# Attention and experts on one core: q, k, v and w3 laid out ahead of the kernel, and w3 times w_out as three rounded products

## The chip, the cores and the metric

The kernel runs on one core of a Trainium2 chip. The metric is the device time of one execution in microseconds (us). The core has five engines with a queue each: TensorE (PE, matrix products), VectorE (DVE), ScalarE (ACT), GpSimd (POOL) and SyncE (SP, which here only issues transfers). They meet through semaphores.

## The reference

```python
# attention: batch 4, 8 heads, 576 tokens, head size 64, window of 128 tokens
scores = scale * q @ k.T
scores = where(0 <= i - j < 128, scores - slope[h] * (i - j), -1e9)
attn = softmax(scores); x = (attn @ v) as rows of 512, 2304 tokens
# experts: one of 8 for each token
logits = x @ w_gate + modality_bias[modality_id]
e = argmax(logits); gate = softmax(logits)[e]
x = gate * (relu(x @ w1[e]) @ w2[e])          # 512 -> 1024 -> 512
# gated product
out = ((x @ m_w1) * (x @ m_w2)) @ m_w3 @ m_wout   # 512 -> 1024 -> 1024 -> 512
```

All inputs and outputs are float32. The kernel multiplies m_w3 by m_wout once (1024x1024 by 1024x512) and uses the product, called w34.

## The kernel before

**Attention.** Two heads form a pair; there are 16 pairs (PAIRS), each with five tiles of 128 queries (QT, the last of 64). PE, DVE, ACT and POOL each run a function `pair` for every pair, in an order written out by hand, and hand tiles over to each other. For a tile PE multiplies q and k of both heads (`scores`), DVE adds the bias, negates and takes the extreme (`biased_scores`, sets neg_ready), ACT takes the exponential (`exp_tile`), PE transposes the probabilities (`transpose_prob`), DVE or ACT copies them out of PSUM (`evac_probT`), and PE multiplies them by v (`prob_v`). Once a pair is through, ACT copies the result (`evac_oT`), PE turns it into rows and multiplies by the gate weights (`rows_and_logits`), DVE normalises (`normalise`, sets normed), and POOL copies the rows into x_sb and stages the bias of the pair after the next (`stage_bias`). q and k come from memory as rows; PE transposes them in nine half tiles each (`transpose_rows`) and ACT copies them into qT and kT.

**Transfers of SP.** A pair of q, k or v is four transfers each (two heads, a large part and a tail). SP issues q, k and v of pairs 0 and 1 first, then small tables, then each pair's loads behind a semaphore. w_out (two transfers of 1 MB) and the first four chunks of w3 (0.5 MB each) are issued in one go ahead of v of pairs 14 and 15.

**The late product.** Behind the last pair PE makes w34 in eight chunks g of 128 rows. `late_transpose(g)` transposes chunk g of w3 in eight matmuls, ACT copies it out (`late_w3T_out`), `late_times_wout(g)` multiplies in eight float32 matmuls, and ACT copies the result (`late_rows_out`), which SP stores. Meanwhile DVE works out which expert each token has, the slot of each token (slots_ready), the number of experts (experts_ready) and the tables of steps (tables_ready); POOL scatters the rows of x into memory in sorted order (20 indirect transfers) and SP loads the first tiles. Behind experts_ready ACT issues the first expert's weights:

```python
            late_rows_out(0)
            late_w3T_out(2)
            act.wait_ge(lg_ready, PAIRS)
...
            act.wait_ge(experts_ready, 1)
...
            for g in range(1, FC - 4):
                late_rows_out(g)
                late_w3T_out(g + 2)
```

**Experts and the gated product.** They use rounded products: a matrix is split into a part rounded to fp32r (hi) and the rest (lo), and the helper `three` adds hi x hi, hi x lo and lo x hi. Their code isn't touched by the change.

Of the kernel before, what the change touches and what calls it, by code (L numbers as in the profile page):

```python
# [19 lines left out]
def attention_moe_kernel(nc, q, k, v, modality, w_gate, mod_bias, w1, w2, m_w1, m_w2, m_w3, m_wout, out):  # L20
# [4 lines left out]
    B, H, S, D = q.shape  # L25
# [21 lines left out]
    LATE_BUFS = 4  # L47
# [4 lines left out]
    LOADS = 4 * 16  # L52
    QK_LOADS = 8 * 16
# [51 lines left out]
    q_raw = [a(f"q_raw{j}", [P, QT, 2, D]) for j in range(2)]  # L105
    k_raw = [a(f"k_raw{j}", [P, QT, 2, D]) for j in range(2)]
# [4 lines left out]
    kT = [a(f"kT{j}", [P, S]) for j in range(2)]  # L111
# [12 lines left out]
    assert a.at <= R_ODD and a2.at <= R_STEP, (a.at - R_ODD, a2.at - R_STEP)  # L124
# [3 lines left out]
    late_w3 = [o(f"late_w3{j}", [P, F]) for j in range(LATE_BUFS)]  # L128
    late_w3T = [o(f"late_w3T{j}", [P, FC, P]) for j in range(2)]
# [3 lines left out]
    rel = o("rel", [P, 2 * P])  # L133
# [8 lines left out]
    assert o.at <= R_STAGE  # L142
# [44 lines left out]
    q_heads = q.rearrange("b h s d -> (b h) s d")  # L187
    k_heads = k.rearrange("b h s d -> (b h) s d")
    v_heads = v.rearrange("b h s d -> (b h) s d")
# [6 lines left out]
    w3_rows = m_w3.rearrange("(c p) g -> p c g", p=P)  # L196
# [8 lines left out]
    with ExitStack() as ctx:  # L205
# [3 lines left out]
        def sem(name):  # L209
# [11 lines left out]
        qT_psum, qT_ready, pads_set, kT_psum, kT_ready = map(  # L221
            sem, ("qT_psum", "qT_ready", "pads_set", "kT_psum", "kT_ready"))
        s_psum, neg_ready, prob_ready, probT_psum, pv_done = map(
            sem, ("s_psum", "neg_ready", "prob_ready", "probT_psum", "pv_done"))
        probT_by_act, probT_by_dve, tails_zeroed = map(sem, ("probT_by_act", "probT_by_dve", "tails_zeroed"))
# [9 lines left out]
        late_T_psum, late_T_ready, late_psum, late_ready = map(sem, ("late_T_psum", "late_T_ready", "late_psum", "late_ready"))  # L235
# [47 lines left out]
        def probT_landed(p, i):  # L283

            if i == 2:
                return probT_by_act, p + 1
            return probT_by_dve, p * 4 + (1, 2, 0, 3, 4)[i]

        o_tail = bank[7][:, 512 - TAIL:512]

        def late_T_bank(g, half):

            return bank[half if g == 0 else 6 - g % 2 * 2 + half]
# [9 lines left out]
        def _(sp):  # L303
            def load_head(dst, src, landed):
                sp.dma_start(dst[:, 0:QT - 1, :],
                             src[:, 0:(QT - 1) * P, :].rearrange("o (i p) d -> p (o i) d", p=P)).then_inc(landed, 16)
                sp.dma_start(dst[0:TAIL, QT - 1, :],
                             src[:, (QT - 1) * P:S, :].rearrange("o p d -> p (o d)")).then_inc(landed, 16)

            def load_qk(p, j):  # L310
                for raw, src in ((q_raw[j], q_heads), (k_raw[j], k_heads)):
                    for h in range(2):
                        load_head(raw[:, :, h, :], src[ds(p * 2 + h, 1), :, :], qk_ld[j])

            def load_v(p, j):
                for h in range(2):
                    load_head(v_sb[j][:, :, h, :], v_heads[ds(p * 2 + h, 1), :, :], v_ld[j])

            def load_wout(j):
                half = FC // 2  # L320
                sp.dma_start(wout_sb[:, j * half:(j + 1) * half, :], wout_rows[:, j * half:(j + 1) * half, :]).then_inc(wout_ld, 16)
# [15 lines left out]
            def load_late(g):  # L337
                sp.dma_start(late_w3[g % LATE_BUFS], w3_rows[:, g, :]).then_inc(late_ld[g % LATE_BUFS], 16)
# [11 lines left out]

            next_qk(2, 0)
# [8 lines left out]
            for g in range(LATE_BUFS):  # L360
                load_late(g)
# [1110 lines left out]
```

## Time and profile before

| | us |
|---|---|
| median of 3 runs (lowest to highest) | 801.46 (798.71 to 803.53) |
| profiled execution | 802.97 |
| its span, first to last instruction | 801.1 |
| busy: PE / DVE / ACT / POOL | 753.9 / 310.5 / 213.8 / 176.4 |

The attention ends at about 175 us of the span, the late product at 239, the experts and the gated product take the rest. A row of a timeline gives start, duration, engine, source line, operation, output and input, and in brackets the idle time before it with what ended it. Instructions that follow each other are merged (x8), and PE's records overlap, so the step from start to start is what counts there.

### The profile page before, as it was taken

Reading aid. Unit: us, or ns where it says so; the run is one execution under the profiler, and the core shown is the slowest. Engines: PE = TensorE matmul, PEld = TensorE weight load, DVE = VectorE, ACT = ScalarE, POOL = GpSimd, SP = SyncE. Lnnn points to the kernel's source line nnn. Section 1 sums busy time; section 2 is a strip of 40 time slices with the busy share of each in tenths; the row PEclk is TensorE's granted clock in tenths of the full one; section 3 lists DMA queues with packets and bytes.
Section 4 is the critical chain, followed back from the end, with each engine's and each line's share of the span. In section 5 each row is a group of like instructions: output and inputs, shape, how many; then the busy total and the mean of one; then the engine's idle time right before and its main releaser. Section 6 shows DMA issues by size and latency. Waiting matters only on the chain.

```text
span 801.1 us, 15289 instructions
## 1 busy us (share of the span) xinstructions
PE 753.9 (94%) x4824; PEld 619.7 (77%) x4825; DVE 310.5 (39%) x830; ACT 213.8 (27%) x587; POOL 176.4 (22%) x196
## 2 busy tenths in 40 slices
PE   3899999799998999999999987999999999999995
PEld 2566666564547888888888867989999899998994
DVE  2577777668116454445445541121111211112111
ACT  3588878641422200000001203212212121121120
POOL 6011111115620620000002605222212222222221
PEclk9899999979999999999999998999999999999998
DMA  4344444805854330000010523010020100200001
GB/s 91 84 105 97 95 97 103 257 28 179 309 153 161 121 132 26 13 26 17 23 26 16 181 83 104 1 65 14 1 79 1 66 13 0 79 0 26 14 0 40
DMA packets 80168, 58.60 MB, mean 73 GB/s; under 512 B 65408, under 2 KB 65408, under 8 KB 80128
## 3 DMA queue, kind: packets, MB, share of 16 engines
q1 hardware_dynamic: 71872, 33.91, 15.9%
q10 hardware_dynamic: 5344, 14.68, 5.4%
q0 software_dynamic: 2912, 9.48, 3.1%
q8 instruction: 25, 0.41, 0.2%
q14 instruction: 15, 0.12, 0.0%
HBM read 42.55 MB, written 11.57 MB: 68 GB/s over the span
## 4 chain that ended last, share of the span: by engine, by line
PE 88%; DVE 4%; issue 4%; SPq 3%; DVEq 0%; ACT 0%; DMA 0%; POOL 0%; POOLq 0%
PE bank2and L1252 5%; PE bank4and L1105 4%; PE bank4and L1107 4%; PE bank4and L1106 4%; PE bank0and L1410 4%; PE bank0and L1412 4%; PE bank0and L1411 4%; PE bank2and L1410 4%; PE bank2and L1412 4%; PE bank2and L1411 4%; PE bank0and L1105 4%; PE bank6and L1107 4%; PE bank6and L1105 4%; PE bank0and L1107 4%; PE bank0and L1106 4%; PE bank6and L1106 4%
## 5 line engine op out<-in xcount | busy, mean ns | idle before, releaser
L490 POOL TENSOR_TENSOR wall<-stage,wall 128x2048 fp32r<-128x2048 f32 (+1 forms) x10 | 46.0, 4608 | 225.6 <-ACT wall L697 155.3
L1082 DVE TENSOR_TENSOR ab_sb<-a_sb,bank2and 128x384 f32<-128x384 f32 x48 | 26.6, 554 | 175.3 <-PE bank2and L1412 175.3
L583 ACT ACTIVATE prob<-neg_s,neg_max 128x256 f32<-128x256 f32 (+2 forms) x160 | 74.4, 469 | 26.0 <-DVE neg_max L814 26.0
L513 POOL TENSOR_TENSOR abT_lo<-ab_sb,abT_hi 128x384 fp32r<-128x384 f32 x48 | 48.6, 1014 | 143.9 <-ACT abT_hi L722 143.9
L718 ACT ACTIVATE a_sb<-bank0and 128x384 f32<-128x384 f32 x48 | 23.6, 492 | 175.2 <-PE bank0and L1412 175.2
L1410 PE MATMUL bank0and<-yT_hi,wall 128*128 128x384 f32 x192 | 65.0, 338 | 1.5 <-DVE yT_lo L1073 1.5
L1412 PE MATMUL bank0and<-yT_hi,wall 128*128 128x384 f32 x192 | 64.8, 337 | 0.0
L1411 PE MATMUL bank0and<-yT_lo,wall 128*128 128x384 f32 x192 | 64.7, 337 | 0.0
L1412 PE MATMUL bank2and<-yT_hi,wall 128*128 128x384 f32 x192 | 64.1, 334 | 0.0
L1411 PE MATMUL bank2and<-yT_lo,wall 128*128 128x384 f32 x192 | 64.1, 334 | 0.0
L1410 PE MATMUL bank2and<-yT_hi,wall 128*128 128x384 f32 x192 | 64.1, 334 | 0.0
L1105 PE MATMUL bank4and<-wall,hT_hi 128*128 x152 | 60.8, 400 | 2.0 <-DVE hT_lo L1010 1.5
L1133 PE MATMUL bank0and<-kT,qT 64*128 64x256 f32 (+2 forms) x224 | 55.1, 424 | 7.7 <-DVE neg_max L814 5.4
L1105 PE MATMUL bank0and<-wall,sx_hi 128*128 x152 | 60.9, 401 | 0.7 <-DVE sx_lo L996 0.7
L1107 PE MATMUL bank4and<-wall,hT_lo 128*128 x152 | 59.5, 392 | 0.0
L1107 PE MATMUL bank0and<-wall,sx_lo 128*128 x152 | 59.4, 390 | 0.0
L1106 PE MATMUL bank4and<-wall,hT_hi 128*128 x152 | 59.3, 390 | 0.0
L1106 PE MATMUL bank0and<-wall,sx_hi 128*128 x152 | 59.2, 390 | 0.0
L1105 PE MATMUL bank6and<-wall,abT_hi 128*128 128x512 f32 x144 | 57.6, 400 | 0.0
L1107 PE MATMUL bank6and<-wall,abT_lo 128*128 128x512 f32 x144 | 56.3, 391 | 0.0
L1106 PE MATMUL bank6and<-wall,abT_hi 128*128 128x512 f32 x144 | 56.1, 389 | 0.0
L697 ACT ACTIVATE wall<-stage 128x2048 fp32r<-128x2048 f32 x4 | 7.7, 1917 | 166.2 <-PE bank4and L1107 150.8
(228 smaller groups left out, 1479.0 us busy)
## 6 DMA issues: line engine op xcount, KB each, us to landing
stage<-in_moe_w ACTq DMA_DIRECT2D x12, 1024.0 KB, 5.3
x_cur<-x_sorted SPq DMA_DIRECT2D x28, 256.0 KB, 2.7
q_raw<-in_q SPq DMA_DIRECT2D x32, 128.0 KB, 2.3
k_raw<-in_k SPq DMA_DIRECT2D x32, 128.0 KB, 2.3
v_sb<-in_v SPq DMA_DIRECT2D x32, 128.0 KB, 2.3
late_w<-in_moe_w SPq DMA_DIRECT2D x8, 512.0 KB, 10.2
y_cur<-y_sb SPq DMA_DIRECT2D x5, 768.0 KB, 3.6
wout_sb<-in_moe_w_out SPq DMA_DIRECT2D x2, 1024.0 KB, 7.0
```

The source lines that it names most:

```text
L490: return pool.tensor_tensor(wall[:, ds(lo_at, CH)], stage[j % 2], wall[:, ds(hi_at, CH)].bitcast(F32), ALU.subtract)
L513: pool.tensor_tensor(abT_lo[:, f, :], ab_sb[f % 2], abT_hi[:, f, :].bitcast(F32), ALU.subtract).then_inc(ab_lo_done, 1)
L583: act.activation(prob[u][0:rows, 0:nk], neg_s[u % 5][0:rows, 0:nk], ACT.Exp, scale=-1.0, bias=neg_max[0:rows, u:u + 1], accum_out=rowsum[j ...
L1082: dve.tensor_tensor(ab_sb[f % 2], a_sb[f % 2], bank[2 + f % 2][:, 0:BN], ALU.mult).then_inc(ab_ready, 1)
L1105: pe.matmul(dst, hi, whi, start=begin, stop=False)
L1106: pe.matmul(dst, hi, wlo, start=False, stop=False)
L1107: return pe.matmul(dst, lo, whi, start=False, stop=end)
L1133: ins = pe.matmul(score_bank(i, h)[:, 0:nk], qT[j][heads, i * P:(i + 1) * P], kT[j][heads, k0:k0 + nk], start=True, stop=True)
L1252: ins = pe.matmul(late_bank(g), late_w3T[g % 2][:, n, :], wout_sb[:, n, :], start=(n == 0), stop=(n == FC - 1))
L1410: pe.matmul(dst, wall[:, at:at + P], yT_hi[:, kc, :], start=(kc == 0), stop=False)
L1411: pe.matmul(dst, wall[:, at:at + P], yT_lo[:, kc, :], start=False, stop=False)
L1412: ins = pe.matmul(dst, wall[:, at + LO:at + LO + P], yT_hi[:, kc, :], start=False, stop=(kc == KC - 1))
```

## The change

1. On the host, numpy lays out q and k by channel (a pair is 128 channels x 640 tokens, padded with zeros), v by token tile, and w3 as transposed chunks. The kernel loads each with one transfer straight into qT, kT, v_sb and the buffers of w3; `transpose_rows`, `evac_qT`, `evac_kT`, `late_transpose` and `late_w3T_out` are gone, as are the memsets of the paddings and of xo.
2. The order within a pair is new on PE, DVE and ACT: the transposes of tile 3 and 4 and prob_v of the pair before move, ACT copies tile 3 of the transposed probabilities in place of tile 2, and `inverse_sums` is done earlier.
3. w34 is made with `three`, 24 rounded matmuls a chunk. The parts of chunks 0 and 1 of w3 are made by POOL in pairs 0 to 7, those of w_out by POOL in pairs 8 to 15 (one of eight in each pair); for chunks 2 to 7 ACT rounds (`late_high`) and DVE subtracts (`late_low`), the latter placed between parts of the routing.
4. SP issues two chunks of w3 ahead of the loads of pair 2, w_out in four transfers at pairs 3 to 6, chunk 2 of w3 at pair 7; there are three buffers for w3 in place of four.

```diff
-    LATE_BUFS = 4
+    LATE_BUFS = 3
+    EARLY = 2
+    WOUT_LOADS = 4
@@ sync
+            def load_pair(dst, src, p, landed):
+                sp.dma_start(dst, src[ds(p, 1), :, :].rearrange("o p c -> p (o c)")).then_inc(landed, 16)
             def next_qk(p, j):
-                sp.wait_ge(kT_psum, p - 1)
+                sp.wait_ge(s_psum, (p - 1) * QT)
...
+            for g in range(EARLY):
+                load_late(g)
             next_qk(2, 0)
             next_qk(3, 1)
-            with sp.Fori(0, PAIRS // 4 - 1) as it:
-                for n in range(4):
-                    p = it * 4 + (n + 2)
-                    next_v(p, n % 2)
-                    next_qk(p + 2, n % 2)
-            load_wout(0)
-            load_wout(1)
-            for g in range(LATE_BUFS):
-                load_late(g)
-            next_v(PAIRS - 2, 0)
-            next_v(PAIRS - 1, 1)
+            for p in range(2, PAIRS):
+                next_v(p, p % 2)
+                if p + 2 < PAIRS:
+                    next_qk(p + 2, p % 2)
+                if 3 <= p < 3 + WOUT_LOADS:
+                    load_wout(p - 3)
+                elif p == 3 + WOUT_LOADS:
+                    load_late(EARLY)
+            for g in range(EARLY):
+                sp.wait_ge(early_split, (g + 1) * FC // EARLY)
+                load_late(LATE_BUFS + g)
@@ gpsimd
-                for j in range(2):
-                    pool.memset(xo[j], 0.0)
...
+            def feed_pair(it, j):
+                pool.wait_ge(neg_ready, (it * 2 + j + 1) * UNITS)
+                stage_bias(((it + 1) % 2) * 2 + j, j)
...
+            def split_wout(n):
+                row, hi_row, lo_row = [t[:, ds(n, 1), :] for t in (wout_sb, wout_hi, wout_lo)]
+                pool.tensor_copy(hi_row, row).then_inc(wout_hi_done, 1)
+                pool.wait_ge(wout_hi_done, n + 1)
+                past_wait(pool)
+                pool.tensor_tensor(lo_row, row, hi_row.bitcast(F32), ALU.subtract).then_inc(wout_split, 1)
+
+            for g in range(EARLY):
+                pool.wait_ge(late_ld[g], 16)
+            with pool.Fori(0, FC // 2) as it:
+                for j in range(2):
+                    feed_pair(it, j)
+                    split_early_w3T(it * 2 + j)
+                    keep_rows(it, j)
+            pool.wait_ge(wout_ld, WOUT_LOADS * 16)
+            with pool.Fori(FC // 2, PAIRS // 2) as it:
+                for j in range(2):
+                    feed_pair(it, j)
+                    split_wout(it * 2 + (j - FC))
+                    keep_rows(it, j)
@@ scalar
             def pair(p, half, j, col, is_first, is_last):
                 exp_tile(p, j, 0)
-                if not is_last:
-                    evac_qT(p + 1, 1 - j)
                 exp_tile(p, j, 1)
-                if not is_last:
-                    evac_kT(p + 1, 1 - j, 3)
                 exp_tile(p, j, 2)
                 if not is_first:
                     evac_oT(p - 1)
-                evac_probT(p, 2)
                 exp_tile(p, j, 3)
                 exp_tile(p, j, 4)
+                evac_probT(p, 3)
...
+            def late_high(g):
+                act.wait_ge(late_ld[g % LATE_BUFS], (g // LATE_BUFS + 1) * 16)
+                act.wait_ge(o_rows_psum, PAIRS) if g == 2 else act.wait_ge(late_psum, g - 2)
+                act.activation(w3T_hi[g % 3], late_w3T[g % LATE_BUFS], ACT.Copy).then_inc(late_hi_done, 1)
...
             late_rows_out(0)
-            late_w3T_out(2)
+            late_high(3)
...
             for g in range(1, FC - 4):
                 late_rows_out(g)
-                late_w3T_out(g + 2)
+                late_high(g + 3)
@@ vector
+            def late_low(g):
+                dve.wait_ge(late_hi_done, g - 1)
+                dve.tensor_tensor(w3T_lo[g % 3], late_w3T[g % LATE_BUFS], w3T_hi[g % 3].bitcast(F32), ALU.subtract).then_inc(late_lo_done, 1)
...
+            late_low(2)
             dve.wait_ge(ranks_psum, 1)
...
             dve.tensor_copy(slot_idx.rearrange("p i b -> p (i b)"), slotf).then_inc(slots_ready, 1)
+            late_low(3)
...
             dve.tensor_copy(tab_count, count_f).then_inc(experts_ready, 1)
+            late_low(4)
@@ tensor
                 scores(p, j, 1)
                 if not is_first:
-                    transpose_prob(p - 1, 4)
+                    prob_v(p - 1, None, 1 - j, 3)
+                transpose_prob(p, 0, is_first)
                 scores(p, j, 2)
...
-                prob_v(p, this, j, 1, is_first)
-                if not is_last:
-                    pe.wait_ge(qT_ready, p + 2)
-                    pe.wait_ge(kT_ready, p + 2)
-                    scores(p + 1, 1 - j, 0)
+                transpose_prob(p, 3)
+                if not is_last:
+                    pe.wait_ge(qk_ld[1 - j], after * QK_LOADS)
+                    past_wait(pe)
+                    scores(p + 1, 1 - j, 0)
+                prob_v(p, this, j, 1, is_first)
                 prob_v(p, this, j, 2)
-                transpose_prob(p, 3)
+                transpose_prob(p, 4)
...
             def late_times_wout(g, chunks):
                 if chunks[0] == 0:
-                    pe.wait_ge(late_T_ready, 2 * g + 2)
-                    pe.wait_ge(late_ready, g - 1) if g >= 2 else pe.wait_ge(wout_ld, 32)
+                    if g < EARLY:
+                        pe.wait_ge(early_split, (g + 1) * FC // EARLY)
+                        pe.wait_ge(wout_split, FC)
+                    else:
+                        pe.wait_ge(late_lo_done, g - EARLY + 1)
+                        pe.wait_ge(late_ready, g - 1)
                 for n in chunks:
-                    ins = pe.matmul(late_bank(g), late_w3T[g % 2][:, n, :], wout_sb[:, n, :], start=(n == 0), stop=(n == FC - 1))
+                    part = slice(n * P, (n + 1) * P)
+                    ins = three(late_bank(g), w3T_hi[g % 3][:, part], w3T_lo[g % 3][:, part], wout_hi[:, n, :], wout_lo[:, n, :],
+                                n == 0, n == FC - 1)
...
-            transpose_prob(PAIRS - 1, QT - 1)
             prob_v(PAIRS - 1, None, 1, 3)
+            pe.wait_ge(normed, PAIRS)
             prob_v(PAIRS - 1, None, 1, 4)
-            late_transpose(0)
+            late_times_wout(0, range(0, 2))
             rows_and_logits(PAIRS - 1, HP - 1)
-            late_transpose(1)
-            late_times_wout(0, range(0, 5))
+            late_times_wout(0, range(2, 6))
             pe.wait_ge(onehot_ready, 1)
```

## Rows read from the trace of the kernel before

**Rows 1.** The page's section 4, the chain that ended last, by engine.

```profile
PE 88%; DVE 4%; issue 4%; SPq 3%; DVEq 0%; ACT 0%; DMA 0%; POOL 0%; POOLq 0%
```

**Rows 2.** Busy time by stage; last three: clock, DMA share, GB/s.

```profile
26.93:38.77 11.84, 10.88 (x122) 8.01 (x118) 6.22 (x29) 6.80 (x24) 0.06 (x1) 0.71 0.30 69
38.77:147.68 108.91, 101.03 (x1375) 71.58 (x1373) 82.58 (x349) 88.46 (x325) 15.27 (x25) 1.00 0.46 108
147.68:174.64 26.96, 21.49 (x224) 14.27 (x220) 15.04 (x62) 13.29 (x50) 3.82 (x6) 0.81 0.39 130
...
175.66:239.59 63.93, 63.78 (x213) 32.08 (x213) 25.75 (x90) 17.63 (x27) 28.25 (x22) 1.00 0.61 205
```

**Rows 3.** Timeline of PE, pairs 0 to 2.

```profile
14.33 0.77 PE L1113 MATMUL bank6and<-ident,q_raw 64*128 64x64 f32 x9 [2.55 <-DMA k_raw<-in_k]
...
23.59 0.80 PE L1133 MATMUL bank0and<-kT,qT 64*128 64x128 f32 x4
...
26.62 0.49 PE L1113 MATMUL bank6and<-ident,q_raw 64*128 64x64 f32 x9 [0.92 <-DMA k_raw<-in_k]
...
37.21 0.49 PE L1133 MATMUL bank0and<-kT,qT 64*128 64x128 f32 x4
```

**Rows 4.** Timeline of POOL, ACT and DVE, the first 12 us.

```profile
6.66 1.20 POOL L443 MEMSET xo<- 128x640 f32 x2
...
8.22 1.28 ACT L560 ACT_TABLE_LOAD   x1 [8.08 <-PE bank6and L1113]
...
11.97 0.29 DVE L814 CUSTOM_DVE_ANT_0 neg_s<-bank0and,pair_bias 128x128 f32<-128x128 f32 x1 [7.08 <-PE bank0and L1133]
```

**Rows 5.** Timeline of PE in pair 7.

```profile
84.03 0.47 PE L1113 MATMUL bank6and<-ident,q_raw 64*128 64x64 f32 x9
84.28 0.43 PE L1133 MATMUL bank0and<-kT,qT 64*128 64x256 f32 x1
...
89.44 0.47 PE L1113 MATMUL bank2and<-ident,prob 64*128 64x64 f32 x8 [0.28 <-DVE probT L770]
```

**Rows 6.** Timeline of SP's queue and of PE near pair 14.

```profile
143.31 2.07 SPq L338 DMA_DIRECT2D late_w<-in_moe_w  x4
...
158.33 1.12 PE L1165 MATMUL bank4and<-probT,v_sb 128*64 128x256 f32 x4 [3.84 <-issue]
```

**Rows 7.** Timeline of PE: a late chunk, and the first expert product.

```profile
193.43 1.04 PE L1243 MATMUL bank4and<-ident,late_w 128*128 128x128 f32 x8
194.31 7.03 PE L1252 MATMUL bank2and<-wout_sb,late_w3T 128*128 128x512 f32 x16
...
239.93 0.40 PE L1106 MATMUL bank0and<-wall,sx_hi 128*128 x1
...
244.96 0.39 PE L1107 MATMUL bank0and<-wall,sx_lo 128*128 x1
```

**Rows 8.** Timeline of DVE, ACT and POOL in the late stage.

```profile
182.11 0.30 DVE L885 COPY onehot_e<-onehot 128x160 f32<-128x160 f32 x1
...
185.83 0.17 DVE L902 CAST slot_idx<-slotf 128x20 uint32<-128x20 f32 x1
...
192.96 0.17 DVE L943 CAST tab_count<-count_f 128x4 int32<-128x4 f32 x1
...
212.97 2.29 DVE L975 TENSOR_TENSOR wall<-stage,wall 128x2048 fp32r<-128x2048 f32 x1 [13.60 <-ACT wall L631]
...
196.44 0.60 ACT L617 ACTIVATE late_out<-bank2and 128x512 f32<-128x512 f32 x1 [8.59 <-issue]
...
216.86 7.78 POOL L499 MEMSET y_sb<- 128x9216 f32 x1 [5.18 <-DMA x_sorted<-x_sb,slot_idx]
```

**Rows 9.** POOL's groups of instructions, shapes apart, from 16 us on.

```profile
L490 POOL TENSOR_TENSOR wall<-stage,wall 128x2048 fp32r<-128x2048 f32 x6 | 27.6, 4608 | 181.9 <-ACT wall L697 155.3 <-ACT wall L705 26.6
...
L478 POOL COPY x_sb<-xo 128x640 f32 x16 | 11.7, 730 | 135.0 <-DVE xo L790 135.0
L432 POOL COPY pair_bias<-bias 128x512 f32 x16 | 9.8, 612 | 8.3 <-DVE neg_max L814 8.3
```

More of the change, by code:

```diff
@@ L51, in attention_moe_kernel @@
     LIKELY = SURE + 4
-    LOADS = 4 * 16
-    QK_LOADS = 8 * 16
+    LOADS = 16
+    QK_LOADS = 2 * 16
     OW = D + E
@@ L110, in attention_moe_kernel @@
     qT = [a2(f"qT{j}", [P, QT * P]) for j in range(2)]
-    kT = [a(f"kT{j}", [P, S]) for j in range(2)]
+    kT = [a(f"kT{j}", [P, QT * P]) for j in range(2)]
     prob = [a(f"prob{j}", [P, 2 * P]) for j in range(UNITS)]
@@ L123, in attention_moe_kernel @@
     pair_bias = [a(f"pair_bias{j}", [P, 2, 2 * P]) for j in range(2)]
-    assert a.at <= R_ODD and a2.at <= R_STEP, (a.at - R_ODD, a2.at - R_STEP)
+    SPLIT_AT = R_EVEN + 3 * WE * 4
+    assert a.at <= SPLIT_AT, a.at - R_EVEN
+    early_hi = Region(SPLIT_AT)("early_hi", [P, EARLY * F], F32R)
+    early_lo = Region(SPLIT_AT + EARLY * F * 4)("early_lo", [P, EARLY * F], F32R)
+    third = Region(R_EVEN + WE * 4)
+    w3T_hi = [early_hi[:, 0:F], early_hi[:, F:2 * F], third("third_hi", [P, F], F32R)]
+    w3T_lo = [early_lo[:, 0:F], early_lo[:, F:2 * F], third("third_lo", [P, F], F32R)]
     o = Region(R_ODD)
     wout_sb = o("wout_sb", [P, FC, DM])
-    late_w3 = [o(f"late_w3{j}", [P, F]) for j in range(LATE_BUFS)]
-    late_w3T = [o(f"late_w3T{j}", [P, FC, P]) for j in range(2)]
+    landed_w3T = o("landed_w3T", [P, LATE_BUFS * F])
+    late_w3T = [landed_w3T[:, j * F:(j + 1) * F] for j in range(LATE_BUFS)]
+    wout_lo = Region(R_ODD)("wout_lo", [P, FC, DM], F32R)
+    wout_hi = o("wout_hi", [P, FC, DM], F32R)
     late_out = [o(f"late_out{j}", [P, DM]) for j in range(2)]
@@ L283, in probT_landed @@
         def probT_landed(p, i):
-            if i == 2:
+            if i == 3:
                 return probT_by_act, p + 1
-            return probT_by_dve, p * 4 + (1, 2, 0, 3, 4)[i]
+            return probT_by_dve, p * 4 + min(i, 3) + 1
         o_tail = bank[7][:, 512 - TAIL:512]
-        def late_T_bank(g, half):
-            return bank[half if g == 0 else 6 - g % 2 * 2 + half]
         def late_bank(g):
@@ L384, in _ @@
             load_x(1, 1)
-            for g in range(FC - LATE_BUFS, FC):
+            for g in range(FC - 2, FC):
                 store_late(g)
@@ L987, in _ @@
             dve.wait_ge(pair_bias_ready, PAIRS + 2)
-            first_expert_low(range(2))
+            late_low(6)
+            first_expert_low(range(1))
+            late_low(7)
+            first_expert_low(range(1, 2))
             def split_x(s):
@@ L1114, in half_transposes @@
                 return ins
-            def transpose_rows(raw, first_bank, done):
-                for i in range(QT):
-                    to = slice(i * HALF, (i + 1) * HALF)
-                    ins = half_transposes([bank[first_bank + g][:, to] for g in range(2)],
-                                          raw[:, i, :, :].rearrange("p h d -> p (h d)"), 2 if i < QT - 1 else 1)
-                ins.then_inc(done, 1)
             def scores(p, j, i):
```

186 lines of the change are left out of this document (66 added, 120 removed).

## The prediction

> **What bounds the kernel now.** I read the chain that ended last first [rows 1]: TensorE (PE) holds 88% of it, so the change is worth what it takes off PE's own order of work, plus the waits of PE that it removes, less those that it adds. Next came the busy time by stage [rows 2]. From the start of pair 2 to that of pair 14 twelve pairs take 108.91 us, 9.08 us each, at full clock. Pair 1 takes 11.84 us at clock 0.71. The last stretch of the attention takes 26.96 us at 0.81. From the last rows_and_logits (175.66) to the first expert product (239.59) PE is busy 63.78 of 63.93 us with the late product of w3 and w_out. Everything behind 239.59 (561.5 us) isn't touched; I carry it over unchanged, since its loads, stores and splits stand in the same order relative to the first expert product.
>
> Then I read the timelines of three places. At the start PE waits for loads [rows 3]; in a steady pair it has only short waits [rows 5]; and near pair 14 it waits 3.84 us for v, which stands in SP's queue behind 4 MB of w_out and w3 [rows 6]. PE has its two clock levels, 2.4 and 1.2 GHz: the four score matmuls of tile 0 take 0.80 us in pair 0 and 0.49 us at full clock [rows 3]. After the wait for v the clock falls, hence the mean of 0.81 of that stretch [rows 2].
>
> **The change part by part.**
>
> *Start, pair 0.* VectorE's (DVE's) first score tile began at 11.97 [rows 4], after 8 loads, 18 transposes and four copies. Now q and k are two loads, and tile 0 waits for POOL's `cleared` instead. POOL's clearing ended just after its memsets of xo (6.66 + 1.20, then two small ones); without them and two pads it ends about 6.7. Gain 5.3. The table load of ScalarE (ACT), 1.28 us [rows 4], used to run ahead of need in front of the first copy; now it stands between the first neg_max and the first exp: loss 1.3. PE's next scores stood behind the transposes of pair 1, which began at 14.33 after 2.55 us of waiting [rows 3], and now start 0.4 us after the first tile is negated: gain 2.4. The wait of 0.92 us at 26.62 for pair 2's loads goes, and so do the transposes around pair 0 (some 0.5 us per nine at the lower clock): 1.0 for two sets. Sum 5.3 - 1.3 + 2.4 + 0.9 + 1.0 = 8.3 us. POOL waits for the first two w3 chunks only after its constants, and SP issues them behind the small loads at about 11 us; the stalled POOL next owes the bias of pair 2, not wanted before some 26 us.
>
> *Pair 1.* Before: 11.84 us with a fall of the clock in it. PE won't have been dense before it now either, so the lower level may come in again: from 8.3 (never) to 11.8 (as before). I take 10.0, the middle: gain 1.8.
>
> *The steady pairs, 13 of them (2 to 14).* PE loses nine transposes of q and nine of k. The nine of q start at 84.03 and the scores behind them at 84.28 [rows 5], so 0.25 us, both sets 0.50 us. The pair holds two waits of 0.28 us for DVE, of which one is shown at 89.44. If nothing is hidden behind new waits the pair is 9.08 - 0.50 - 0.56 = 8.0 us; if both waits stay 8.6; if the relay PE, DVE, ACT, PE sets the pair whatever PE holds, 9.08. In the new order the third transpose still waits for exp of tile 2 and the fourth score for the third neg_max, but scores 1 to 3 have fewer transposes between them and the relay between two of them is 1.5 us, which PE's other work nearly fills. ACT loses four copies a pair (its 88.46 busy of 108.91 us had little room) and DVE (82.58) keeps its load. I take 8.3: gain 13 x 0.78 = 10.1 us; ends 5.7 (8.64) and 14 (8.0), and 0 for the relay.
>
> *POOL in these pairs.* It had two copies a pair, 0.61 us for 512 columns and 0.73 for 640 [rows 9]. It gains a rounding copy and a subtraction: at most 512 columns, 0.61 and, from 4.608 us for 2048 columns [rows 9], 1.15 to 1.3. So about 3.3 us of work in an 8.3 us pair. Its bias is due a whole pair later, so this costs nothing while it stays under the pair. The Trainium skill ("GPSIMD Engine Reference", 1. Specifications) speaks against this part: POOL shares its SBUF interfaces with VectorE, and the two contend when a DVE instruction has two SBUF inputs. In the rows of before such overlap is only brief; by the rule some DVE operations of the pair would lengthen, by the rows none does.
>
> *The jam before pair 14.* w_out now goes in four loads at pairs 3 to 6, two w3 chunks before the loop and one at pair 7, each behind the v and q/k that are due. The wait of 3.84 us goes, and with it the slow clock behind it. A mean of 0.81 over 26.96 us is (1 - 0.81) x 26.96 / 0.5 = 10.2 us at the lower level. Pair 1 had 6.9 by the same working and lost 11.84 - 9.08 = 2.8; by that share 10.2 would lose 4.1, and I take 2.9, since the relay's waits don't grow with the clock. Gain 3.9 + 2.9 = 6.8.
>
> *The last pair.* Product 0 needs the last of eight splits of w_out. POOL does it behind the copy of pair 14's rows and a bias copy: 0.7 + 0.6 + 0.6 + 1.3 us behind normalise(14), where PE is ready after about 1.3 and only then would go on. I count 1.3 us lost, after subtracting what PE still does; rows_and_logits of the last pair stands behind it and so does the whole routing. Ends 0 and 2.5.
>
> *The late product.* Before, a chunk of w3 is eight transposes (0.88 us, 193.43 to 194.31) and eight full-precision matmuls (7.03, less the 0.16 by which records overlap) [rows 7]: 7.75 us, eight of them 62.0. After, 24 rounded matmuls. The same helper starts 23 of them from 239.93 to 244.96 [rows 7], 22 steps, 0.2286 us apart: 5.49 us a chunk, 43.9 for eight. The record of one says 0.39, but they overlap; what counts is the step.
> Now the waits. Counted from the last rows_and_logits (R): the ranks need onehot_e, ready at 182.41 = R + 6.75 [rows 8]. Before, PE filled that time; now it has 1.25 + 4 x 0.686 = 4.0 us of work: 2.8 us idle. DVE's slot table comes at R + 10.3 before and carries late_low(2) in front now (1.2 us, half of the 2.29 for 2048 columns [rows 8]); late_low(3) follows it, so experts_ready moves from R + 17.5 (192.96 + 0.17) to E = R + 19.8. ACT waits for it before late_rows_out(1) (196.44 + 0.60, that is E + 3.9 = R + 23.7, behind two DMA issues), and product 3 needs that row out of its bank. Products 1 and 2 end at R + 19.8: PE is idle 4.0 us. That is the wait that takes the removed work's place. After it everything holds: low parts 4 to 7 come at about R + 26, 31, 35 and 38, each ahead of its product. x arrives: the scatter ended 31.0 us behind the slots (185.83 + 0.17 to 216.86), so R + 42.4, and 3.6 us later x, R + 46, while PE asks at R + 49.7.
> Sum: 1.25 + 2.75 + 2.8 + 0.65 (ranks) + 1.4 + 7 x 5.49 + 4.0 + 0.6 (transposes of x) = 51.9 us in place of 63.93. Gain 12.0.
> The 4.0 us of idle PE are as long as the wait for v that the clock fell behind, so I expect a fall here: about 6.7 us (pair 1's 6.9) at half speed, 3.3 lost. The Trainium skill ("TensorE: Matmul & The Clock Gate", HAM oscillation) has the same rule, that a PE idle between bursts starts the next at the lower clock; the trace agrees at 158.33. Gain left 8.7.
>
> **Sum.** 8.3 + 1.8 + 10.1 + 6.8 - 1.3 + 8.7 = 34.4 us. The profiled execution took 802.97 us (span 801.1), so 768.6; it lies 1.5 us above the median shown, so 767.
>
> **The rivals.**
> A, *quicker*: no fall of the clock in the late stage (3.3) and pairs of 8.0 us (3.9), perhaps a pair 1 at full clock (1.7): 758. For it: products 1 and 2 are dense before the idle. Against: the row at 158.33.
> B, *the relay sets the pair*: PE's gap closes with waits, 9.08 us a pair stays: 767 + 10 = 777. For it: ACT and DVE are each busy three quarters of the time and each score waits for the one before. Against: two waits of only 0.28 us a pair.
> C, *the three products don't step at 0.23 us*: their low parts or the reload of weights hold them at the 0.39 us of a record. Then a chunk is 24 x 0.39 = 9.4 us, longer than before's 7.75, the idle stretches vanish, and the late stage is some 77 in place of 55.2 us: 789. Against it are the 22 steps above, of the same form.
> D, *slower*: POOL becomes the bound. Its roundings and subtractions share a queue with the bias of the pair after next. It decides only from the point at which POOL's pair passes PE's 8.3 us; for the whole to lose, sixteen pairs would have to last 10.5 us and more, so the two new operations would have to take 9 us in place of 1.9: 805. The rows give no such price; only the shared interface speaks for it.
> E, *no gain at the loads*: 2560-byte rows in large loads meet w_out and jam elsewhere, so that 7 to 10 us of stall return: 776.
>
> **How the numbers follow.** Forecast 0.46 (own range 762 to 773), A 0.18, B 0.17, E 0.09, C 0.05, D 0.03, and 0.02 for a result within 0.5%, which is about what a measurement of this kernel can tell from no change. The range 755 to 780 takes in A, B and E. Faster 0.95, same 0.02, slower 0.03.
>
> **What would show it.** The first DVE score tile near 6.7 us; pair starts 8.3 us apart; no wait for v near pair 14 and the clock at full level through it; the last rows_and_logits near 150; in the late stage matmul starts 0.229 us apart, PE idle 2.8 us before the ranks and 4.0 us before product 3, then a lower clock for some us; the first expert product near 205. It is wrong if pairs keep 9 us, if the late stage is longer than 57 us, or if the part behind the first expert product changes from 561.5 us.

## The result and the profile after

The changed kernel takes 765.45 us (median of 4 runs, 761.16 to 766.70) against 801.49 us (4 runs, 798.71 to 803.53): ratio 0.9543, 95% interval 0.9496 to 0.9590. Forecast were 767 us and a range of 755 to 780. The profiled execution took 765.55 us with a span of 763.8.

The page's counts of the changed kernel, then the chain that ended last:

```profile
PE 721.1 (94%) x4536; PEld 612.6 (80%) x4537; DVE 322.8 (42%) x834; ACT 191.1 (25%) x513; POOL 201.4 (26%) x224
...
PE 87%; DVE 6%; issue 3%; ACT 1%; POOL 1%; DVEq 0%; ACTq 0%; POOLq 0%
```

SPq, 3% of the old chain [rows 1], is gone from it. PE still holds it. The same view by stage as [rows 2], cut at the same events (start of pair 1, of pair 2, of pair 14, last rows_and_logits, first expert product, end):

```profile
18.59:26.99 8.40, 7.92 (x99) 5.47 (x98) 6.50 (x26) 5.30 (x20) 0.73 (x1) 1.00 0.17 44
26.99:123.67 96.68, 89.95 (x1155) 62.45 (x1155) 85.45 (x352) 74.12 (x278) 32.10 (x49) 1.00 0.46 152
123.67:145.53 21.86, 18.69 (x214) 12.71 (x213) 17.15 (x61) 12.62 (x48) 9.21 (x12) 0.93 0.23 85
145.53:201.66 56.13, 49.97 (x216) 40.31 (x215) 32.88 (x95) 13.81 (x16) 31.34 (x22) 0.91 0.66 214
201.66:763.80 562.14, 544.22 (x2800) 485.59 (x2800) 172.29 (x264) 77.54 (x127) 115.46 (x94) 0.99 0.15 49
```

Against before, in us gained, the forecast's share beside it (its 10.1 for 13 pairs and 6.8 - 1.3 for the end are cut here at pair 14, 0.78 of it moved over):

| part | forecast | measured |
|---|---|---|
| start and pair 0 (26.93 to 18.59) | 8.3 | 8.3 |
| pair 1 (11.84 to 8.40) | 1.8 | 3.4 |
| pairs 2 to 13 (108.91 to 96.68) | 9.3 | 12.2 |
| pair 14 to the last rows_and_logits (27.98 to 21.86) | 6.3 | 6.1 |
| late stage (63.93 to 56.13) | 8.7 | 7.8 |
| the rest (561.5 to 562.1) | 0 | -0.6 |
| sum | 34.4 | 37.3 |

PE's timeline of the changed kernel: starts of tile 0's scores, the waits, and single matmuls of the three products.

```profile
5.08 0.80 PE L1133 MATMUL bank0and<-kT,qT 64*128 64x128 f32 x4 [5.08 <-DMA kT<-in_k]
...
24.10 1.23 PE L1185 MATMUL bank6and<-ident_wg,oT 64*128 64x72 f32 x20
...
128.49 1.23 PE L1185 MATMUL bank6and<-ident_wg,oT 64*128 64x72 f32 x20
...
142.71 0.76 PE L1113 MATMUL bank2and<-wout_hi,early_hi 128*128 128x512 f32 x1 [2.26 <-POOL wout_lo L491]
...
145.53 1.51 PE L1185 MATMUL bank6and<-ident_wg,oT 64*128 64x72 f32 x20
...
152.52 0.71 PE L1248 MATMUL bank0and<-onehot_e,upper 128*128 128x160 f32 x2 [2.51 <-DVE onehot_e L886]
...
160.02 0.39 PE L1115 MATMUL bank2and<-wout_hi,early_lo 128*128 128x512 f32 x1
...
166.82 0.39 PE L1115 MATMUL bank2and<-wout_hi,third_lo 128*128 128x512 f32 x1
...
170.55 0.76 PE L1113 MATMUL bank2and<-wout_hi,early_hi 128*128 128x512 f32 x1 [3.34 <-ACT late_out L623]
171.12 0.63 PE L1114 MATMUL bank2and<-wout_lo,early_hi 128*128 128x512 f32 x1
171.54 0.63 PE L1115 MATMUL bank2and<-wout_hi,early_lo 128*128 128x512 f32 x1
...
201.66 0.50 PE L1113 MATMUL bank0and<-wall,sx_hi 128*128 x1 [0.31 <-DVE sx_lo L1004]
```

Compare it with [rows 3] and [rows 7]. The wait for v near pair 14 is gone; three waits stand where there was solid work: 2.26 us for POOL's last split of w_out, 2.51 for onehot_e, 3.34 for ACT's late_rows_out(1), 8.1 us together. Forecast were 1.3, 2.8 and 4.0, also 8.1. Between the waits the matmuls of the three products are 0.227 us apart: from the one at 160.02, inside product 1, to 166.82, the last of product 2, are 30 steps. After them they are 0.42 us apart (171.12 to 171.54), PE's lower level.

The other engines at the three places:

```profile
6.98 0.29 DVE L816 CUSTOM_DVE_ANT_0 neg_s<-bank0and,pair_bias 128x128 f32<-128x128 f32 x1 [2.65 <-POOL zero L441]
...
7.38 1.28 ACT L596 ACT_TABLE_LOAD   x1 [7.25 <-DVE neg_max L816]
...
141.24 1.32 POOL L491 TENSOR_TENSOR wout_lo<-wout_sb,wout_hi  x1 [0.18 <-POOL wout_hi L488]
...
169.81 0.60 ACT L623 ACTIVATE late_out<-bank2and 128x512 f32<-128x512 f32 x1 [11.92 <-issue]
```

The first score tile is DVE's at 6.98 instead of 11.97 [rows 4], and ACT's table load now stands exposed in front of the first exp. late_rows_out(1) is through at 170.41, the last rows_and_logits + 24.9 (forecast + 23.7): its bank was full at about 161.6 (156.12, where product 1 begins, + 24 x 0.228), but ACT sat in its wait for the expert table.

### The profile page after: what moved, and what is told of

It is laid out like the page before. It is cut to its first block, busy times and chain, and to the rows that moved or that the text cites. A ratio compares the mean times of both kernels' runs of the same rounds, so it can differ in the third digit from the quotient of the medians.

```text
span 763.8 us, 14274 instructions
## 1 busy us (share of the span) xinstructions
PE 721.1 (94%) x4536; PEld 612.6 (80%) x4537; DVE 322.8 (42%) x834; ACT 191.1 (25%) x513; POOL 201.4 (26%) x224
## 4 chain that ended last, share of the span: by engine, by line
PE 87%; DVE 6%; issue 3%; ACT 1%; POOL 1%; DVEq 0%; ACTq 0%; POOLq 0%
PE bank4and L1113 5%; PE bank4and L1115 5%; PE bank4and L1114 5%; PE bank6and L1115 4%; PE bank6and L1113 4%; PE bank0and L1380 4%; PE bank6and L1114 4%; PE bank0and L1382 4%; PE bank0and L1381 4%; PE bank2and L1380 4%; PE bank2and L1381 4%; PE bank2and L1382 4%; PE bank0and L1113 4%; PE bank0and L1115 4%; PE bank0and L1114 4%
## 5 line engine op out<-in xcount | busy, mean ns | idle before, releaser
L1133 PE MATMUL bank0and<-kT,qT 64*128 64x256 f32 (+2 forms) x224 | 52.8, 399 | 5.4 <-DMA kT<-in_k 5.1
L1121 PEld LDWEIGHTS bank2and<-ident,prob 64*128 64x128 f32 x512 | 26.9, 145 | 31.3 <-issue 29.7
```

What stands on the lines that cost most here:

```text
L1121: ins = pe.transpose(dst[g], src[rows], ident[rows, rows])
L1133: ins = pe.matmul(score_bank(i, h)[:, 0:nk], qT[j][heads, i * P:(i + 1) * P], kT[j][heads, k0:k0 + nk], start=True, stop=True)
```

## The experiments

All ratios are to runs of the kernel before on the same chip. A second series of the unchanged changed kernel is the reference; it and the parts of the profile that repeat show how far a single execution moves.

**The changed kernel again.**

> The changed kernel as it is, for comparison on the same chip: 764 to 767 us.

764.81 us, ratio 0.9537 (0.9512 to 0.9562). Its profile has the same waits (2.26, 2.53, 3.33 us) and the same 8.03 us a pair, and puts the last rows_and_logits at 145.19.

**One part alone: inputs laid out by numpy, no rounded products.**

```
                 for n in chunks:
                     part = slice(n * P, (n + 1) * P)
-                    ins = three(late_bank(g), w3T_hi[g % 3][:, part], w3T_lo[g % 3][:, part], wout_hi[:, n, :], wout_lo[:, n, :],
-                                n == 0, n == FC - 1)
+                    ins = pe.matmul(late_bank(g), late_w3T[g % LATE_BUFS][:, part], wout_sb[:, n, :], start=(n == 0), stop=(n == FC - 1))
...
```

All splits on POOL, ACT and DVE are left out as well, product 0 is finished ahead of the ranks, and chunks 3 to 7 of w3 are each loaded once a product has freed a buffer; the loads of w_out and of the first three chunks stay where the change put them.

> The changed kernel with the late product back in full precision (w3 still comes transposed from the host; no splits on POOL, ACT or DVE; product 0 is finished ahead of the ranks). Theory: the three products save 8 x (6.87 - 5.49) = 11 us of matmul time, but the changed kernel pays 2.3 + 2.5 + 3.3 us of waits for the parts and some 5.6 us of low clock behind them, so leaving them out costs nothing: late stage 56 us as in the changed kernel, last rows_and_logits 3 to 4 us earlier, 759 to 763 us. Rival: the three products earn their 11 us, this kernel is 8 to 11 us slower than the changed one: 773 to 777 us.

762.48 us, 0.9500 (0.9477 to 0.9524): not slower than with the rounded products, by the medians 2 to 3 us quicker, though the intervals overlap. PE's timeline of this kernel:

```profile
128.82 1.24 PE L1163 MATMUL bank6and<-ident_wg,oT 64*128 64x72 f32 x20
...
142.64 1.34 PE L1163 MATMUL bank6and<-ident_wg,oT 64*128 64x72 f32 x20
...
164.35 27.70 PE L1206 MATMUL bank2and<-wout_sb,landed_w3T 128*128 128x512 f32 x64 [0.36 <-ACT late_out L611]
...
199.34 0.49 PE L1091 MATMUL bank0and<-wall,sx_hi 128*128 x1
```

Its late stage is 56.70 us, with no wait over 0.36 us. So 7.2 of the 7.8 us that the late stage gained (63.93 to 56.70) come without the rounded products, from w3 arriving transposed; the rounded products take about 11 us of PE's work out (8 x (8 x 0.859 - 24 x 0.228), the first from [rows 7]) and the waits and the clock take it back, 0.6 us being left. Ahead of that stage they cost the wait for POOL: 145.53 against 142.64.

**The change undone at one queue: v ahead of w_out and w3, in the kernel before.**

```
+            next_v(PAIRS - 2, 0)
+            next_v(PAIRS - 1, 1)
             load_wout(0)
...
-            next_v(PAIRS - 2, 0)
-            next_v(PAIRS - 1, 1)
```

> The kernel before with one edit: v of pairs 14 and 15 is issued ahead of w_out and w3. Theory: PE's wait of 3.84 us for v goes, and the low clock behind it: 6.8 us less than before, 794 to 796 us. Rival: the 4 MB then come too late for the late product, which waits instead: 798 us or more.

795.29 us, 0.9917 (0.9898 to 0.9935): 6.6 us by the medians, forecast 6.8. Busy time of this kernel over the place where the wait stood; the column after the engines is the clock:

```profile
158.00:160.00 2.00, 1.92 (x22) 1.09 (x20) 1.28 (x6) 1.64 (x7) 0.00 (x0) 1.00 0.94 324
160.00:170.00 10.00, 8.91 (x121) 7.26 (x118) 6.94 (x26) 4.93 (x15) 1.28 (x2) 1.00 0.94 359
```

PE has no wait of 1 us or more here from pair 2 to the end of the late product. One change of order removes the wait for v and the lower clock with it. In this profile the last rows_and_logits stands at 167.80, 7.9 us earlier than before.

**Which engine sets a pair?** 18 transposes of a constant are put back into each pair of the changed kernel on PE; in a second kernel four copies a pair on ACT (their results aren't used).

```
+                    if not is_last:
+                        past_wait(pe)
+                        idle_transposes()
                     prob_v(p - 1, None, 1 - j, 4)
```

> The changed kernel with 18 half transposes a pair put back on PE, in one place between the third score and prob_v of tile 4, for 14 pairs; their result isn't used, and the transfers and ACT's copies stay gone. Theory: PE sets the pair, which gets longer by the 0.5 us of the transposes, 8.0 to 8.5 us: 7 us more than the changed kernel, 772 us. Rival: the relay between the engines sets the pair and hides them: 765 to 767 us.

```
                 exp_tile(p, j, 0)
+                if not is_last:
+                    idle_copies(scratch[0])
                 exp_tile(p, j, 1)
+                if not is_last:
+                    idle_copies(scratch[1])
```

> The changed kernel with four copies a pair put back on ACT, of the sizes of those of qT and kT (512 and 64 columns, twice), in their old places behind exp of tiles 0 and 1; they read and write SBUF and nobody waits for them. Theory: PE sets the pair and ACT had room for them before (88.5 busy of 108.9 us with them), so they cost little: at most 0.2 us a pair, 765 to 768 us. Rival: half of the 1.05 us a pair that the change gained came from ACT's copies: 0.5 us a pair, 772 us.

772.38 us (0.9631, 0.9611 to 0.9651) and 767.53 us (0.9566, 0.9548 to 0.9584). rows_and_logits of the first pair and the thirteenth behind it, first in the kernel with PE's work, then in that with ACT's:

```profile
23.99 1.23 PE L1185 MATMUL bank6and<-ident_wg,oT 64*128 64x72 f32 x20
...
134.85 1.24 PE L1185 MATMUL bank6and<-ident_wg,oT 64*128 64x72 f32 x20
```

```profile
26.16 1.24 PE L1194 MATMUL bank6and<-ident_wg,oT 64*128 64x72 f32 x20
...
132.78 1.26 PE L1194 MATMUL bank6and<-ident_wg,oT 64*128 64x72 f32 x20
```

(134.85 - 23.99) / 13 = 8.53 us and 8.20, against (128.49 - 24.10) / 13 = 8.03 in the changed kernel. 0.50 us of PE work costs 0.50 us, all of it; four copies on ACT cost 0.17. PE sets the pair; ACT, whose busy time the copies raised by about 1.1 us a pair, is near, not the bound. DVE, which is busy 85.45 of 96.68 us and for which PE still waits in most pairs, wasn't varied. Pairs without any split on POOL take (128.82 - 24.45) / 13 = 8.03 too.

**The wait for POOL: the splits of w_out moved ahead within POOL's pairs.**

```
+                feed_pair(it, 0)
                 for j in range(2):
-                    feed_pair(it, j)
                     split_wout(it * 2 + (j - FC))
-                    keep_rows(it, j)
+                keep_rows(it, 0)
+                feed_pair(it, 1)
+                keep_rows(it, 1)
```

> The changed kernel with both w_out splits of two pairs made in the first of them, so that the last is ready in pair 14. Theory: the 2.26 us wait of product 0 goes, and 1.2 us of low clock in its first six matmuls; the last rows_and_logits and all behind it come 3.4 us earlier: 762 us. Rival: POOL with 3.8 us of splits in one pair holds up the bias or DVE, and the pairs get longer by as much: 765 us or more.

760.58 us, 0.9477 (0.9454 to 0.9501): 4.8 us less than the second series by the ratios (0.0060 x 801), 4.2 by the medians. PE's timeline of this kernel:

```profile
136.35 1.23 PE L1187 MATMUL bank6and<-ident_wg,oT 64*128 64x72 f32 x20
...
140.39 0.50 PE L1115 MATMUL bank2and<-wout_hi,early_hi 128*128 128x512 f32 x1
...
141.99 1.34 PE L1187 MATMUL bank6and<-ident_wg,oT 64*128 64x72 f32 x20
```

The last two rows_and_logits are 5.64 us apart, against 9.20 in the changed kernel (136.33 to 145.53) and 7.91 in its second series (137.28 to 145.19). The second series has the same wait of 2.26 us, but its clock didn't fall behind it. So the wait costs 2.27 us, and the lower clock 1.29 more in those executions where it comes.

**The wait for the ranks: all of product 0 and a quarter of product 1 ahead of it.**

```
-            late_times_wout(0, range(2, 6))
+            late_times_wout(0, range(2, FC))
+            late_times_wout(1, range(0, 2))
             pe.wait_ge(onehot_ready, 1)
...
-            late_times_wout(0, range(6, FC))
-            for g in range(1, FC - 1):
+            late_times_wout(1, range(2, FC))
+            for g in range(2, FC - 1):
```

> The changed kernel with product 0 finished and product 1 begun ahead of the ranks, so that PE has no idle there. Theory: the wait only moves. ACT reaches late_rows_out(1) at a time that DVE's chain sets, so product 3 starts when it did, and its wait grows from 3.3 to some 7 us: 765 us, no change. Rival: 2.5 us of wait and 1.5 us of low clock are saved: 761 us.

762.73 us, 0.9517 (0.9490 to 0.9545), which can't be told from the reference's 0.9537. In the profile the 2.51 us are gone and came back at product 3:

```profile
168.87 0.76 PE L1113 MATMUL bank2and<-wout_hi,early_hi 128*128 128x512 f32 x1 [6.72 <-ACT late_out L623]
```

3.34 became 6.72. Product 3 still waits for the same row on ACT and begins only 1.1 us earlier, counted from the last rows_and_logits (23.9 us behind it for 25.0). The late stage is 53.79 us (144.98 to 198.77) in place of 56.13, with one fall of the clock fewer.

**The wait for ACT: late_rows_out(1) ahead of ACT's wait for the expert table.**

```
             late_rows_out(0)
             late_high(3)
+            late_rows_out(1)
+            late_high(4)
...
-            for g in range(1, FC - 4):
+            for g in range(2, FC - 4):
```

> The changed kernel with late_rows_out(1) and late_high(4) ahead of ACT's wait for experts_ready. Theory: product 3's wait of 3.34 us goes and with it the low clock behind it (2.8 us): 6 us less than the changed kernel, 759 to 760 us. Rival: the wait is set by DVE's low part 4 or by the transfer of the chunk, and stays: 765 us.

765.30 us, 0.9541 (0.9516 to 0.9565): no gain, and the expectation missed. The wait at product 3 is gone, and the late stage takes 49.51 us (147.72 to 197.23), 6.6 less. It was given back at the third tile of x; PE's timeline, then SP's queue of this kernel:

```profile
214.33 0.66 PE L1267 MATMUL bank4and<-ident,x_cur 128*128 128x128 f32 x4 [2.55 <-DMA x_cur<-x_sorted]
```

```profile
209.23 1.73 SPq L379 DMA_DIRECT2D x_cur<-x_sorted  x2
```

SP issues that load behind the store of late chunk 7, which waits for ACT's late_rows_out(7) at 206.81, behind weight loads. PE came early and met a queue that hadn't moved. Of the 6.6 us gained 3.4 went there, the wait and a lower clock behind it (the stretch behind the first expert product is 565.6 us for 562.1), and 2.2 in an attention that ended later in this execution (147.72 for 145.53) and that the edit doesn't touch; 1.0 is left (span 762.8). 2.1 of the 2.2 stand in pair 1, where PE stays at its lower level longer: tile 3's scores of pair 1 in the changed kernel, then in this one:

```profile
22.23 0.68 PE L1133 MATMUL bank0and<-kT,qT 64*128 64x256 f32 x4
```

```profile
23.85 1.16 PE L1135 MATMUL bank0and<-kT,qT 64*128 64x256 f32 x4
```

Pair 1 takes 8.40 us in the changed kernel (18.59 to 26.99), 9.40 in its second series (18.60 to 28.00), 10.52 here (18.60 to 29.12) and 7.91 in the run with the three edits together (18.50 to 26.41), though none of these edits is at work there. It varies from one execution to the next; its mean over many isn't known.

**The three edits together.**

> The changed kernel with the three rearrangements of the runs before in one: w_out split a pair earlier, PE filled ahead of the ranks, ACT's copy of product 1 ahead of experts_ready. Theory now: PE is no longer what sets the late stage; slots, scatter, x and the second half of the first expert's weights are, so of 2.3 + 2.5 + 3.3 us of waits only that of w_out, which holds up the routing too, comes back in full: 758 to 761 us, about the run with w_out alone (760.6), with a new wait of PE for x. Rival: the gains add (3.4 + 4 + 6 us): 751 to 753 us.

761.21 us, 0.9481 (0.9458 to 0.9505), no better than the POOL edit alone. PE waits for x twice:

```profile
188.86 1.02 PE L1270 MATMUL bank4and<-ident,x_cur 128*128 128x128 f32 x4 [2.95 <-DMA x_cur<-x_sorted]
...
209.43 1.09 PE L1270 MATMUL bank4and<-ident,x_cur 128*128 128x128 f32 x4 [2.62 <-DMA x_cur<-x_sorted]
```

**Is it the wait or the clock behind it?** 14 matmuls of constants fill PE's wait at product 3; the wait itself stays.

```
+                if g == 3:
+                    for n in range(14):
+                        pe.matmul(bank[6], wout_hi[:, 0, 0:P], wout_hi[:, 0, :], start=True, stop=True)
                 late_times_wout(g, range(FC))
```

> The changed kernel with 14 rounded matmuls into an unused bank in front of product 3, so that PE works for 3.2 us where it waited; their result isn't used. Theory: the clock stays at its upper level, product 3 takes 5.5 in place of 8.3 us, and the kernel is 2 to 3 us shorter (762.5 to 763.5), or less by what the routing chain takes back. Rival: the lower clock has another cause than the wait, or costs nothing: product 3 still starts its first 14 matmuls 0.427 us apart, 765 us.

761.91 us, 0.9496 (0.9477 to 0.9515), just at the edge of the second series' interval. PE's timeline and 4 us behind it in this kernel, then the same 4 us in the changed one:

```profile
167.17 3.34 PE L1254 MATMUL bank6and<-wout_hi 128*128 128x512 f32 x14
170.35 0.47 PE L1113 MATMUL bank2and<-wout_hi,early_hi 128*128 128x512 f32 x1
...
172.00:176.00 4.00, 4.00 (x19) 3.30 (x19) 3.59 (x15) 0.58 (x1) 3.32 (x3) 1.00 0.98 374
```

```profile
172.00:176.00 4.00, 4.00 (x11) 3.12 (x10) 3.62 (x14) 0.79 (x1) 3.39 (x3) 0.50 1.01 355
```

Product 3 begins at the same time (170.35 against 170.55), at full clock, 19 matmuls in 4 us and not 11. The late stage is 53.27 us (145.33 to 198.60) in place of 56.13: the fall behind the wait cost 2.9 us, nearly as much as the wait. Matmuls without use bought it back. In the medians it is 2.9 us too (764.81 to 761.91).

**The whole chain of waits.** The three edits, DVE's late_low(2) moved behind the slot table (so that the scatter starts earlier), and the third and fourth tile of x issued by SP ahead of the store of chunk 7.

```
-            late_low(2)
             dve.wait_ge(ranks_psum, 1)
...
             dve.tensor_copy(slot_idx.rearrange("p i b -> p (i b)"), slotf).then_inc(slots_ready, 1)
+            late_low(2)
             late_low(3)
...
-            for g in range(FC - 2, FC):
-                store_late(g)
-            with sp.Fori(1, TABLE // 2) as it:
+            store_late(FC - 2)
...
+            next_x(1)
+            store_late(FC - 1)
+            with sp.Fori(2, TABLE // 2) as it:
+                next_x(it)
```

> The three rearrangements, and two edits on the routing chain: late_low(2) goes behind slots_ready (the scatter starts 1.2 us earlier), and SP issues the third and fourth tile of x ahead of the store of chunk 7. Theory: the chain from slots to x sets the late stage, so both edits count in full: 1.2 us at the first tile of x, and the wait of 2.6 us for the third tile with the low clock behind it goes: 756 to 758 us. Rival: the third tile waits for DMA engines busy with weights whatever its place in SP's order, or another link (the second half of the first expert's weights) is next: 760 us.

755.97 us, 0.9414 (0.9391 to 0.9438), the quickest of all: 9 us under the changed kernel. PE's timeline:

```profile
167.74 0.47 PE L1122 MATMUL bank2and<-wout_hi,early_hi 128*128 128x512 f32 x1 [2.09 <-ACT late_out L630]
...
190.47 0.66 PE L1275 MATMUL bank4and<-ident,x_cur 128*128 128x128 f32 x4 [0.43 <-DMA x_cur<-x_sorted]
...
207.35 0.60 PE L1275 MATMUL bank4and<-ident,x_cur 128*128 128x128 f32 x4
```

The late stage takes 49.91 us (142.98 to 192.89). The third tile isn't late at all: PE starts on it 64.4 us behind the last rows_and_logits, 68.1 in the run with the three edits, and with no fall of the clock behind it. That is the order of SP's queue, and the main gain. The first tile is 0.43 us late instead of 2.95, but it comes no sooner: 47.5 us behind the last rows_and_logits in both (190.47 - 142.98, 188.86 - 141.38). PE asks for it later, as it waits 2.09 us at product 3 for ACT again. The slot table is 0.9 us earlier (10.1 us behind the last rows_and_logits for 11.0), and the scatter gives it back: POOL goes on behind it at 43.7 and 43.6. So the expectation's 1.2 us from moving late_low(2) missed, and its total came about at the other link; the two edits weren't run apart. Of the orders tried this is the one in which the rounded products clearly pay: 6.5 us less than the kernel with full-precision matmuls, a good half of the 11 that they take off PE. What the same order of SP's queue would give that kernel wasn't tried; it has no wait for x.

## Why the prediction was right, and where its terms were off

*What was in the sum by its right size.* The start: 8.3 and 8.3, its first steps as given (first DVE tile at 6.98 for about 6.7, the table load exposed with its 1.28 us); pair 1 begins within 0.1 us of 18.59 in the other series too. The jam: 6.8, and alone 6.6 by the medians, 7.9 in its profile. The step of 0.229 us: 0.228. The part behind the first expert product: unchanged within 0.6 us.

*Pair 1: the mechanism failed, 1.8 for 3.4 us.* The term was the middle between "the lower level comes in again" and "never". In the profiled execution PE had not left the lower level when pair 1 began: its first scores at 18.59 run at half speed, it rises at about 19.3 and doesn't fall again, and the pair took 8.40 us. In other executions of the same code the rise came later and the pair took 9.40 and 10.52 us, a gain of 2.4 and 1.3. So 10.0 lies inside what was seen, by another way than the one given, and the 3.4 of the table is one draw.

*The pairs: mis-sized, 8.3 us for 8.03.* I took a value between 8.0 (both short waits vanish) and 8.64 for fear of the relay of PE, DVE and ACT. The pair came to the lower end, but not by that way. The waits didn't vanish: PE's idle time in a pair is 0.56 us ((96.68 - 89.95) / 12) after 0.66 ((108.91 - 101.03) / 12). Two waits of 0.28 us became one at another place; PE's timeline in the changed kernel:

```profile
79.61 0.46 PE L1121 MATMUL bank2and<-ident,prob 64*128 64x64 f32 x8 [0.46 <-DVE probT L772]
```

That 8.0 was the right lower end is luck. Of the 1.05 us that a pair gained the two kernels with work put back show 0.67: PE's transposes count in full, 0.50 of 0.50 us, and ACT's copies, which I had counted at nothing of their own, give another 0.17. The other 0.38 may be the new order within the pair, which no run tried alone; their cause stays open. Rival B (the relay keeps 9.08) is out by this, as is D: POOL's two operations, at most 0.61 and 1.28 us, leave it busy 32.10 of 96.68 us, and pairs without them are as long.

*The contention of POOL and DVE.* "By the rows none does" was wrong for one operation. DVE's product of 128x160 in the routing and the small scaling of the pairs, each first in the changed kernel, then in the one without rounded products, where POOL splits nothing:

```profile
141.48 1.27 DVE L852 TENSOR_TENSOR wt<-midf,mb 128x160 f32<-128x160 f32 x1
...
141.48 0.32 DVE L836 TENSOR_TENSOR wt<-midf,mb 128x160 f32<-128x160 f32 x1
...
L783 DVE TENSOR_SCALAR rinv<-rowsum 128x10 f32<-128x10 f32 x16 | 5.3, 332 | 0.0
...
L767 DVE TENSOR_SCALAR rinv<-rowsum 128x10 f32<-128x10 f32 x16 | 5.3, 334 | 0.0
```

The product takes 1.27 us where POOL's last subtraction runs beside it (141.24 to 142.56), and 0.32 before, without the splits, and with them a pair earlier. That is the direction of the Trainium skill's rule on the interfaces that the two share ("GPSIMD Engine Reference", 1. Specifications), for an instruction with two SBUF inputs. The scaling took 161 ns before and takes as long without POOL's splits as with them, so they aren't its cause. Where it is long, a copy of rows by POOL, which the kernel before has too, began ahead of it, and both end together: the scaling from 35.04 to 35.63, the copy from 34.88 to 35.60. In the kernel before no scaling of the steady pairs meets such a copy; the change does `inverse_sums` earlier. The splits cost the pairs nothing, 8.03 us with and without; what the meeting with the copies costs wasn't measured.

*The last pair: 1.3 us for 2.27, plus the clock.* The chain of POOL's work was the right one; what PE would still do in the meantime I took too long, and I left out the lower clock behind the wait. That the whole stretch from pair 14 on fits (6.1 for 6.3) is luck: the last pair cost 3.56 us in this execution, 2.3 more than forecast, while the jam gave 7.9 for 6.8 in the profile of its own run and pair 14 gained 1.05 for 0.78; the rest of the balance isn't taken apart.

*The late stage: the waits nearly right, the clock not.* Its two waits are 5.85 us for the 6.8 forecast. But I expected one fall of the clock, behind the longer one, and 3.3 us for it. In the profiled execution it fell behind both, for 3.4 and 6.8 us at half speed. 0.7 us of the second stretch lay in the wait itself and cost nothing, so PE worked 3.4 and 6.1 us at half speed, which loses 4.7. 51.9 - 0.95 + 4.7 = 55.7, measured 56.13, forecast 55.2: the same mechanism, somewhat dearer, with 0.5 us not accounted for. By the Trainium skill ("TensorE: Matmul & The Clock Gate", HAM oscillation) bursts with idle between them start at the lower clock; the rows agree for these two waits, if not for every wait (last section), and the filler shows it by removing the idle alone. Rival A (758) needed no fall in the late stage, and is out as a whole, but its other two terms, pairs of 8.0 us and a pair 1 near full clock, came about here; C needed steps of 0.39 us, and the rows show 0.228; E needed stalls at the loads, and PE has none in the pairs.

*The balance.* Pairs and pair 1 gave 4.5 us more than forecast, the end and the late stage 1.1 less, the rest 0.6 less: 37.3 for 34.4. The forecast of 767 us is thus near 765.45 in part because its misses go both ways, and because pair 1 is one draw. What the prediction didn't ask is which part earns the gain. It put the late stage's down to 24 rounded matmuls in place of 8 full ones, while 7.2 of its 7.8 us (63.93 to 56.70) are the transposes that the host took over, and the rounding as placed earned nothing.

## What to carry to other kernels

When work leaves the engine that sets the time, list what it waited behind: each operand's producer, in the order of its own queue, against the new, earlier moment at which it is asked for. A single edit to such a chain can give back most of its gain at the next link (2.51 us became 3.38 more at the next wait; 6.6 ended as nothing in the median), while the one at the head of the chain, POOL's splits, kept its 4 to 5 us. So follow it to the end before judging it. Price a wait of PE at the wait plus the slow stretch that may follow it: here 1.3 us more behind a wait of 2.26, 2.9 more behind one of 3.34, and nothing in some executions. A term of the sum that fits isn't yet a mechanism that holds: look whether the waits that it did away with are gone. And try each part of a compound change alone, since one may carry all of it.

## What the runs showed of the hardware

The fall of the clock behind a wait isn't tied to the wait's length alone. The same wait of 2.26 us in the same kernel, once followed by the lower level, once not; busy time of three microseconds behind it, the changed kernel first, then its second series:

```profile
143.00:146.00 3.00, 3.00 (x12) 1.96 (x11) 0.10 (x1) 0.00 (x0) 0.00 (x0) 0.51 0.00 0
```

```profile
143.00:146.00 3.00, 2.35 (x20) 1.86 (x22) 1.01 (x2) 0.00 (x0) 0.51 (x1) 1.00 0.00 0
```

It isn't tied to the end of the wait either: in the kernel with the whole chain edited PE went on at 167.74 after its 2.09 us, at a clock of 1.00 until about 169.0, and only then was it at half speed.

And the clock's row reads 1.00 ahead of its first change, while the matmuls run at half speed. Tile 0's four scores take 0.80 us at 5.08 here as in [rows 3], and eight matmuls of prob_v at 16.42 take 1.97 us. The row of the stretch around both says 1.00:

```profile
5.08:18.59 13.51, 10.36 (x63) 6.03 (x63) 6.03 (x29) 7.67 (x26) 8.94 (x31) 1.00 0.68 203
...
16.42 1.97 PE L1165 MATMUL bank4and<-probT,v_sb 128*64 128x256 f32 x8
```

The same eight take 1.08 us at 25.80. What says at which level PE runs in the first 20 us and more is the duration of a known matmul, not that row. By such durations the rise came at about 19.3 us here, and at about 24.9 us in the kernel with late_rows_out(1) ahead of ACT's wait, whose code up to there is the same.
